# Routing between an MLP and its experts on one core: keep plane, probabilities, extra TensorE work, 128-column one-hot products and nested optional tiles

### What does this kernel compute?

```python
# x [4, 576, 512]; w_gate [512, 8]; w_local [512, 1]; w1 [8, 512, 1024]; w2 [8, 1024, 512]
logits = einsum('bsd,de->bse', x, w_gate)
local_gate = sigmoid(einsum('bsd,de->bse', x, w_local))
for b, s:
    fresh_e = argmax(logits[b, s])
    e = fresh_e if s == 0 or local_gate[b, s] < 0.5 else prev_e
    prev_e = e
    p = softmax(logits[b, s])
    out[b, s] = p[e] * (relu(x[b, s] @ w1[e]) @ w2[e])
```

### What does the change do?

- The last two of the five row blocks of the last batch (`LEFT_ROWS`: four transposes and a copy each) are taken out of the MLP's task order and run after the routing's transposes.
- The keep plane is turned into its own PSUM tile as soon as it is made, and ScalarE copies it ahead of the exponentials; only the fresh plane is turned after `choice_ready`.
- The probabilities' reduce, add, reciprocal and multiply move from ahead of the scans to gaps behind them.
- `hi_hot` and `low_hot` compare with the int32 numbers directly; two casts are gone. `lane_no` comes after `hi_hot`.
- Both one-hot products have 128 columns (before: 26 and 52).
- `numbers` and `gather_at` come ahead of the reduction of the probabilities.
- TensorE runs transposes of the identity, whose results are not used, at seven places: 12, 4, 8, 20, 14, 8 and 14 of them.
- The first turn of x and ScalarE's first copy no longer wait for `tables`.
- The three branches for tiles 19 to 24 are nested on every engine, and TensorE reads the last tile's weight address ahead of tile 0.

```diff
# tensor and scalar of attention_and_mlp, in the task loop
-            fill = FILL[n]
+            fill = [t for t in FILL[n] if t not in LEFT_ROWS]   # the last two tasks
# tiles_in_pairs (and the same in gpsimd)
-        for t in range(LEAST + 1, TILES, 2):
-            with eng.If(end > t):
+        with ExitStack() as longer:
+            for t in range(LEAST + 1, TILES, 2):
+                longer.enter_context(eng.If(end > t))
                 tile(t, 1)
                 tile(t + 1, 0)
# tensor of experts
+        def keep_busy(to, count):
+            for _ in range(count):
+                nc.tensor.transpose(to[:, 0:P], ident[:], ident[:])
-        pe.wait_ge(choice_ready, 1)
         pe.wait_ge(keep_made, 1)
         for i in range(NT):
-            last = nc.tensor.transpose(p_up[0:2 * BE, i * P:(i + 1) * P], fresh_keep[:, i], ident[:])
+            last = nc.tensor.transpose(p_turn[0:BE, i * P:(i + 1) * P], fresh_keep[:, i, BE:2 * BE], ident[:])
+        last.then_inc(keep_turned, 1)
+        pe.wait_ge(choice_ready, 1)
+        for i in range(NT):
+            last = nc.tensor.transpose(p_up[0:BE, i * P:(i + 1) * P], fresh_keep[:, i, 0:BE], ident[:])
         last.then_inc(choice_turned, 1)
+        for n in range(2):
+            first_weights.turn_left_row(n)
+        keep_busy(p_x, 12)
...
+        keep_busy(p_x, 4)          # behind the totals
...
+        keep_busy(p_x, 8)          # behind the starts
...
+        keep_busy(p_x, 20)         # behind rows_ready
-                last = nc.tensor.matmul(p_turn[:, 512:512 + TPAD], low_hot[:, n], moved_row[:, n], ...)
+                last = nc.tensor.matmul(p_turn[:, 512:512 + P], low_hot[:, n], moved_row[:, n * TPAD:n * TPAD + P], ...)
         last.then_inc(numbers_ready, 1)
+        keep_busy(p_x, 14)
         pe.wait_ge(prob_ready, 1)
...
-            last = nc.tensor.matmul(p_down[:, 0, 0:2 * TPAD], low_hot[:, n], moved_prob[:, n].rearrange("p t k -> p (t k)"), ...)
+            last = nc.tensor.matmul(p_down[:, 0, 0:P], low_hot[:, n], moved_prob[:, 2 * n * TPAD:2 * n * TPAD + P], ...)
         last.then_inc(table_ready, 1)
-        pe.wait_ge(tables, 1)
...
         turn_x(0, 0)
+        keep_busy(p_down[:, 1], 8)
+        pe.wait_ge(tables, 1)
...
             turn_hidden(t)
+            if t == 0:
+                keep_busy(p_down[:, 1], 14)
+        weights_at_end = weights_of(pe.value_load(last_tile[0:1, 0:1], ...))
         end = tiles_in_pairs(pe, tile)
-        down(end, 0, *weights_of(end))
+        down(end, 0, *weights_at_end)
# scalar of experts
+        act.wait_ge(keep_turned, 1)
+        nc.scalar.copy(kept[:], p_turn[0:BE, 0:S]).then_inc(kept_copied, 1)
         act.wait_ge(shifted, 1)
         nc.scalar.activation(prob[:], a8[:], ACT.Exp).then_inc(exp_ready, 1)
-        act.wait_ge(choice_turned, 1)
-        nc.scalar.copy(kept[:], p_up[BE:2 * BE, 0:S]).then_inc(kept_copied, 1)
+        for n in range(2):
+            first_weights.copy_left_row(n)
...
+        x_part(0)
         act.wait_ge(tables, 1)
-        x_part(0)
# vector of experts: exp_ready's wait, reduce and add now behind the scans, the
# reciprocal behind tiles_counted, the multiply behind ends; then
+        v.memset(moved_row[:, N * TPAD:].bitcast(F32), 0.0)
+        v.memset(moved_prob[:, 2 * N * TPAD:].bitcast(F32), 0.0)
         dve.wait_ge(slots_turned, 1)
...
-        v.tensor_copy(lane_f[:], lane_no[:])
-        link(v.tensor_copy(tile_f[:], at_tile[:]))
-        link(v.tensor_tensor(hi_hot[:], tile_no..., tile_f..., ALU.is_equal))
+        v.tensor_tensor(hi_hot[:], tile_no..., at_tile..., ALU.is_equal).then_inc(hi_made, 1)
+        v.tensor_scalar(lane_no[:], slot_no[:], P - 1, None, ALU.bitwise_and).then_inc(hi_made, 1)
...
+        dve.wait_ge(numbers_ready, 1)
+        link(v.tensor_copy(numbers[:], p_turn[:, 512:512 + TILES]))
+        v.tensor_scalar(gather_at[:], numbers[:], -1.0, 0.0, ALU.add, ALU.max).then_inc(gather_ready, 1)
         link(v.tensor_reduce(c1[:], own[:], AX.X, ALU.add))
         link(v.tensor_copy(prob_of[:, :, 0], c1[:]))
         link(v.tensor_tensor(prob_of[:, :, 1], c1[:], prob_of[:, :, 0].bitcast(F32), ALU.subtract))
-        dve.wait_ge(numbers_ready, 1)
-        ...
         v.tensor_tensor(moved_prob..., hi_hot..., prob_of..., ALU.mult).then_inc(prob_ready, 1)
```

More of the change, by code:

```diff
@@ L138 @@
 SPARE = 80
+LEFT_ROWS = range(len(TASKS) - 2, len(TASKS))
 def attention_and_mlp(nc, ctx, keep, A, first_weights):
@@ L765, in tensor, with left_row @@
                 task(t)
+        def left_row(n):
+            task(LEFT_ROWS[n])
+        first_weights.turn_left_row = left_row
     def scalar(act):
@@ L888, in scalar @@
             p, j, _, _ = place(n)
-            fill = FILL[n]
+            fill = [t for t in FILL[n] if t not in LEFT_ROWS]
             if ALONE + 2 <= n + 1 < NBLK:
@@ L913, in scalar, with left_row @@
                 task(t)
+        def left_row(n):
+            task(LEFT_ROWS[n])
+        first_weights.copy_left_row = left_row
     def vector(dve):
@@ L1081, in experts @@
     hi_hot = early("hi_hot", [P, N, TPAD])
-    moved_row = early("moved_row", [P, N, TPAD], F32R)
-    moved_prob = early("moved_prob", [P, N, TPAD, 2], F32R)
+    moved_row = early("moved_row", [P, N * TPAD + P], F32R)
+    moved_prob = early("moved_prob", [P, N * 2 * TPAD + P], F32R)
     a8 = early("a8", [P, N, E])
@@ L1094, in experts @@
     at_tile = early("at_tile", [P, N], I32)
-    lane_f = early("lane_f", [P, N])
-    tile_f = early("tile_f", [P, N])
     prob_of = early("prob_of", [P, N, 2], F32R)
@@ L1136, in experts @@
     choice_ready = sem("choice_ready")
+    keep_turned = sem("keep_turned")
     choice_turned = sem("choice_turned")
@@ L1150, in experts @@
     prob_ready = sem("prob_ready")
+    turned_over = sem("turned_over")
+    hi_made = sem("hi_made")
+    prob_made = sem("prob_made")
     numbers_ready = sem("numbers_ready")
@@ L1299, in gpsimd @@
             scatter(t)
-        for t in range(LEAST + 1, TILES, 2):
-            with pool.If(end > t):
+        with ExitStack() as longer:
+            for t in range(LEAST + 1, TILES, 2):
+                longer.enter_context(pool.If(end > t))
                 scatter(t)
@@ L1317, in tensor @@
         nc.tensor.matmul(p_small[0:BE, 1:2], sooner[:], rank[:, S - 1:S], start=True, stop=True).then_inc(totals_ready, 1)
+        keep_busy(p_x, 4)
         pe.wait_ge(tiles_counted, 1)
         nc.tensor.matmul(p_small[0:BE, 2:3], lesser[:], small[:, 20:21], start=True, stop=True).then_inc(starts_ready, 1)
+        keep_busy(p_x, 8)
         pe.wait_ge(slots_ready, 1)
         pe.wait_ge(slot_made, 1)
+        pe.wait_ge(kept_copied, 1)
         for i in range(NT):
@@ L1332, in tensor @@
             for n in range(part * N // HOT_PARTS, (part + 1) * N // HOT_PARTS):
-                last = nc.tensor.matmul(p_turn[:, 512:512 + TPAD], low_hot[:, n], moved_row[:, n], start=(n == 0), stop=(n == N - 1))
+                last = nc.tensor.matmul(p_turn[:, 512:512 + P], low_hot[:, n], moved_row[:, n * TPAD:n * TPAD + P], start=(n == 0), stop=(n == N - 1))
         last.then_inc(numbers_ready, 1)
+        keep_busy(p_x, 14)
         pe.wait_ge(prob_ready, 1)
@@ L1337, in tensor @@
         for n in range(N):
-            last = nc.tensor.matmul(p_down[:, 0, 0:2 * TPAD], low_hot[:, n], moved_prob[:, n].rearrange("p t k -> p (t k)"), start=(n == 0), stop=(n == N - 1))
+            last = nc.tensor.matmul(p_down[:, 0, 0:P], low_hot[:, n], moved_prob[:, 2 * n * TPAD:2 * n * TPAD + P], start=(n == 0), stop=(n == N - 1))
         last.then_inc(table_ready, 1)
-        pe.wait_ge(tables, 1)
         def turn_x(t, j):
@@ L1395, in tile @@
             turn_hidden(t)
+            if t == 0:
+                keep_busy(p_down[:, 1], 14)
+        weights_at_end = weights_of(pe.value_load(last_tile[0:1, 0:1], min_val=LEAST, max_val=TILES - 1))
         end = tiles_in_pairs(pe, tile)
-        down(end, 0, *weights_of(end))
+        down(end, 0, *weights_at_end)
     def scalar(act):
+        act.wait_ge(keep_turned, 1)
+        nc.scalar.copy(kept[:], p_turn[0:BE, 0:S]).then_inc(kept_copied, 1)
         act.wait_ge(shifted, 1)
         nc.scalar.activation(prob[:], a8[:], ACT.Exp).then_inc(exp_ready, 1)
-        act.wait_ge(choice_turned, 1)
-        nc.scalar.copy(kept[:], p_up[BE:2 * BE, 0:S]).then_inc(kept_copied, 1)
+        for n in range(2):
+            first_weights.copy_left_row(n)
         def upper_pieces(expert, pieces, at_w):
@@ L1467, in vector @@
                         c3[:].rearrange("p (b i) -> p b i", b=B)[:, :, :, None].to_broadcast([P, B, NT, E]), ALU.mult).then_inc(choice_ready, 1)
[L1469 to L1473, removed]
         dve.wait_ge(choice_turned, 1)
@@ L1478, in vector @@
         v.tensor_tensor_scan(rank[:], won[:], won[:], 0.0, ALU.add, ALU.max).then_inc(counted, 1)
+        dve.wait_ge(exp_ready, 1)
+        link(v.tensor_reduce(c1[:], prob[:], AX.X, ALU.add))
```

(29 more changed lines are left out.)

### Where does the old version spend its time?

How to read it: one execution, slowest core, us unless ns; L and a number is a source line. 1 busy time by engine, 2 the same in 40 slices (tenths; PEclk the granted TensorE clock), 3 DMA queues, 4 the chain that set the end, 5 groups by cost and what they waited for, 6 DMA issues and landing times.

```text
span 1119.4 us, 19936 instructions
## 1 busy us (share of the span) xinstructions
PE 1052.2 (94%) x7054; PEld 917.3 (82%) x7055; DVE 512.8 (46%) x1000; ACT 469.2 (42%) x894; POOL 367.9 (33%) x340
## 2 busy tenths in 40 slices
PE   6999899999889999988999998999869999999995
PEld 5766889999679999967999996999757887887784
DVE  4665544545444454545445452222463543335731
ACT  5776534444554443455444343122213442334620
POOL 4455122643403264340326422378110121111111
PEclk9999999999999999999999999999959999999998
DMA  7887051614434361543325113331254533245510
GB/s 165 194 184 186 20 138 46 169 60 118 145 74 95 93 166 49 128 139 80 80 86 144 49 37 120 122 132 39 71 179 142 187 122 124 72 154 185 183 42 31
DMA packets 110649, 127.26 MB, mean 114 GB/s; under 512 B 67213, under 2 KB 67213, under 8 KB 110544
## 3 DMA queue, kind: packets, MB, share of 16 engines
q1 hardware_dynamic: 104480, 114.54, 36.0%
q0 software_dynamic: 3520, 10.75, 3.0%
q10 hardware_dynamic: 2544, 0.59, 0.2%
HBM read 87.90 MB, written 10.22 MB: 88 GB/s over the span
## 4 chain that ended last, share of the span: by engine, by line
PE 85%; ACT 4%; DVE 3%; DMA 3%; issue 3%; SPq 1%; POOL 1%; POOLq 0%; ACTq 0%; DVEq 0%
PE mlp_banks L696 18%; PE mlp_banks L688 18%; PE p_down L1353 11%; PE p_up L1353 8%; PE aux L646 7%; PE score_banks L622 6%; PE score_banks L629 6%; DMA xg<-mlp_rows,gather_at 2%; PE p_turn L1373 1%; PE aux L589 1%; PE p_x L1346 1%; DMA mlp_rows<-z_rows 1%; ACT et_first L814 1%; DVE stat L928 1%; PE mlp_banks L671 1%
## 5 line engine op out<-in xcount | busy, mean ns | idle before, releaser
L788 ACT ACTIVATE ex<-score_banks,stat 128x576 f32<-128x576 f32 x132 | 97.8, 741 | 178.0 <-DVE stat L928 178.0
L468 POOL CAST w_hi<-stage 128x1024 fp32r<-128x1024 f32 x64 | 66.6, 1041 | 288.2 <-PE mlp_banks L688 240.8
L688 PE MATMUL mlp_banks<-u_hi,w_hi 128*128 128x320 f32 (+1 forms) x512 | 157.0, 307 | 3.7 <-ACT u_hi L837 3.3
L696 PE MATMUL mlp_banks<-hid_hi,w_hi 128*128 128x320 f32 (+1 forms) x512 | 158.5, 310 | 0.9 <-DVE hid_lo L976 0.9
L937 DVE SCALAR_TENSOR_TENSOR ex<-score_banks,stat,ex 128x576 f32<-128x576 f32 x132 | 107.7, 816 | 106.6 <-ACT stat L792 105.7
L473 POOL TENSOR_TENSOR w_lo<-stage,w_hi 128x1024 fp32r<-128x1024 f32 (+1 forms) x70 | 154.0, 2202 | 4.8
L688 PE MATMUL mlp_banks<-u_hi,w_lo 128*128 128x320 f32 (+1 forms) x512 | 151.3, 296 | 0.0
L696 PE MATMUL mlp_banks<-hid_lo,w_hi 128*128 128x320 f32 (+1 forms) x512 | 151.3, 296 | 0.0
L696 PE MATMUL mlp_banks<-hid_hi,w_lo 128*128 128x320 f32 (+1 forms) x512 | 151.3, 296 | 0.0
L688 PE MATMUL mlp_banks<-u_lo,w_hi 128*128 128x320 f32 (+1 forms) x512 | 151.3, 295 | 0.0
L1353 PE MATMUL p_down<-weights,hid_upper 128*128 x336 | 111.9, 404 | 5.7 <-issue 5.7
(11 more groups left out here) (231 smaller groups left out, 1950.4 us busy)
## 6 DMA issues: line engine op xcount, KB each, us to landing
stage<-in_moe_w_ch SPq DMA_DIRECT2D x64, 512.0 KB, 3.7
w_raw<-in_moe_w SPq DMA_DIRECT2D x64, 512.0 KB, 5.2
q_tiles<-q_parts SPq DMA_DIRECT2D x30, 320.0 KB, 4.3
q_tiles<-q_parts SPq DMA_DIRECT2D x60, 160.0 KB, 4.2
k_tiles<-k_parts SPq DMA_DIRECT2D x60, 144.0 KB, 3.5
raw_q<-in_q SPq DMA_DIRECT2D x32, 128.0 KB, 3.2
raw_v<-in_v SPq DMA_DIRECT2D x32, 128.0 KB, 2.8
raw_k<-in_k SPq DMA_DIRECT2D x28, 128.0 KB, 2.7
```

The source lines that it names most:

```text
L468: nc.gpsimd.tensor_copy(w_hi[:, n % RING], stage[:, n % 2]).then_inc(w_upper, 1)
L688: last = nc.tensor.matmul(bank[:, 0:w], ch1(a, g, d, c), of[:, d, cols], start=(d == 0 and n == 0), stop=(d == KC - 1 and n == 2))
L696: last = nc.tensor.matmul(bank[:, 0:w], ch2(a, g, q, c), of[:, q, 0:w], start=(q == 0 and n == 0), stop=(q == QUARTER - 1 and n == 2))
L788: nc.scalar.activation(ex_of(n), score_of(n), ACT.Exp, bias=stat[:, n % 4, 0:1], scale=-1.0).then_inc(exp_done, 1)
```

### What were the times without the change?

| what | before |
|---|---|
| median of 3 executions (lowest to highest) | 1121.52 us (1120.58 to 1122.43) |
| profiled execution, its own time | 1121.17 us |
| its span | 1119.4 us |
| mean granted TensorE clock | 0.982 |
| TensorE matmul busy | 1052.2 us (94%) |
| VectorE / ScalarE / GpSimd busy | 512.8 / 469.2 / 367.9 us |
| last gate columns ready (VectorE, L991) | 804.03 us |
| first matmul of the first tile | 832.56 us |
| down product of a middle tile, 24 matmuls of 512 columns | 5.59 us |
| up product, a stretch of 24 matmuls on the chain | 5.58 us |
| 8 transposes of 128x128 (L1373) in a middle tile | 0.87 us |
| last down product ends | 1112.69 us |

### Did it help?

The edit saved 0.73% of the run time.

The changed kernel takes 1113.69 us (median; 1112.26 to 1116.82) and the kernel before, timed again beside it, 1121.82 us (1120.58 to 1125.63). The ratio is 0.9927 with a 95% interval of 0.9914 to 0.9941: 8.2 us gained, 6.6 to 9.6. The forecast was 1113.2 us.

A forecast was written before the change was run, and what follows sets the result against it. The prediction took a chain of small VectorE and TensorE steps in the routing, and TensorE's own program at the end, as bounds. Gains of 3.4 us (routing, first tiles) and 4.9 (end) made 8.3, so 1113.2 us, between 1109 and 1117.5.

The forecast's parts named there:

- The scans start sooner, 1.8 us: Routing: the four probability steps and the keep plane's copy leave the chain ahead of the scans; some 1.8 us gained.
- casts and memsets, 0.2: Routing: casts gone and memsets added nearly cancel, with 0.2 us gained.
- Both one-hot products gain by the clock, 1.8 and 1.5 us: Routing: if added transposes hold full clock, the first product ends 1.8 us sooner, the second some 1.5 us.
- The probability reduction gives 0.7 us back: Routing: the reduction, moved behind the first one-hot product, loses 0.7 us of the gain.
- The gather and the additional register loads become the last wait, 1.5 us back: Ahead of tile 0: the gather and TensorE's extra register loads become the last wait, losing 1.5 us.
- The first up product, 7.32 to 5.8 us: First tile: this product shrinks from 7.32 us towards 5.8, gaining 1.5 us.
- The 14 transposes after tile 0 cost 1.2 us: Behind tile 0: these transposes stand ahead of register loads whose gap is 1.77 us, and cost 1.2 us.
- The gap at the end, 3 us: Before the last down product: 3.34 us of skipped branches and register loads; one skip and no loads saves some 3 us.
- With a short idle time TensorE keeps its clock, 1.9 us for the last down product: End: TensorE idles too briefly to lose its clock; the product goes from 7.52 to 5.6 us, 1.9 us gained.
- The way to slower: 128 columns at half clock would cost 0.11 us more a matmul: One-hot products: clock not held, 40 matmuls cost 4.4 us more, nesting saves nothing; about 1125 us; slower had chance 0.04.

### Why the time came out as forecast, and the shares did not

The main cause of the gain is TensorE's clock, which the 80 added transposes, whose results nobody uses, keep at its upper level for most of the routing. With the whole change but for them the kernel took 1120.83 us against 1121.91 (ratio 0.9983, interval 0.9968 to 0.9998); with them it took 1113.69 against 1121.82 (0.9927, 0.9914 to 0.9941). So the rest of the change is worth 1.9 us by itself, the whole 8.2, and the idle gap at the end is 0.23 us either way. Between these two profiles the transposes gave 2.6 us from the gates to tile 0, 1.5 in the first up product and 1.6 in the last down product, and cost 0.5 behind tile 0; 2.0 us more lie ahead of the gates, where both kernels run the same program. Put into the kernel before and nothing else, the transposes took it from 1122.21 to 1117.82 us (0.9955, 0.9933 to 0.9977); 1.8 us of that is a gap at the end that became shorter for another reason (below).

The mean granted clock bears this out in every execution and not only in the profiled ones: 0.976 to 0.985 in all 58 of the experiments without the transposes, those of the kernel before among them, 0.985 to 0.991 in the 20 with transposes and narrow one-hot products, and 0.991 to 0.995 in the 16 with both transposes and wide products. Which of the seven places of the transposes matter, and whether fewer would do, was not tried.

*The total.* The forecast was 1113.2 us, within half a microsecond of 1113.69. It was a sum of 3.4 us in the routing and the first tiles and 4.9 at the end. The two profiles show 2.95 and 4.77. The two sums were near, but terms within them missed both ways, and the experiments show that part of the causes were others. That the total came within half a microsecond is partly luck: the last down product, 1.7 us of it, was slow again in four of the six kernels with the same short gap ahead of it.

*The scans start sooner, 1.8 us; casts and memsets, 0.2.* Right, though the second came out at twice its size. From the last gate columns to the first scan it was 4.86 us and is 3.19, 1.67 gained, and from the end of the second scan to `low_hot` 5.99 and 5.53, 0.46 gained.

*Both one-hot products gain by the clock, 1.8 and 1.5 us.* Right in direction; 0.9 and 2.0 measured. The first, fed by VectorE, ended 4.42 us after `low_hot` began (5.34 before); it fell short in part because the clock fell to 0.50 in the middle of it, from about 819.2 to 822.6 us. With the branches side by side the clock fell only as this product ended, and it ended 3.87 us after `low_hot` began, so the fall explains 0.55 of the 0.9 us that are missing. The second ran in 2.45 us in place of 4.48. The assumption that the transposes hold full clock was wrong for those 3.4 us. In the trace TensorE was busy all of the two microseconds before the fall; it had been idle for 0.8 us ahead of them, from 816.2 to 817.0 us. What the fall goes by is not shown.

*The probability reduction gives 0.7 us back.* Right: from one product to the other it is 2.48 us where it was 1.81.

*The gather and the additional register loads become the last wait, 1.5 us back.* The mechanism is right, the term too small: from the end of the second product to the first matmul of tile 0 it is 5.78 us where it was 3.32, 2.5 us back. TensorE waits for the gather until 826.55 us, and then its sequencer reads six values in place of three. The rows of two of the three places it reads from show what one costs (form, count, shortest/median/longest ns, first and last start):

```profile
L1430 PEldq TENSOR_LOAD <-last_tile x1: 490/490/490, 826.6 to 826.6; - x1
...
L1388 PEldq TENSOR_LOAD <-weights_at x2: 297/303/309, 828.4 to 830.3; - x2
L1388 PEldq FUSED_REGOPS  x2: 146/148/151, 828.8 to 830.7; - x2
```

About 0.6 us a value with the register operations behind it and the time between. With the three loads of the last tile put back to the end of the program, tile 0 started 24.40 us after the gates, not 26.58, and the end lost nothing: the kernel took 1112.21 us (ratio 0.9924 to its kernel before). The Trainium skill ("Runtime: NRT & Kernel Launch", section "Instruction fetch mechanics") gives about 200 ns a register for this instruction, where it reads from HBM; here, reading from SBUF, it took 297 to 490 ns, and for this case the measurement decides.

*The first up product, 7.32 to 5.8 us.* 5.86 in that execution, but it is not steady: with the transposes it took 5.86, 6.11, 6.51, 7.26 and 8.33 us in the profiles of five kernels, without them 7.32, 7.40 and 8.28. In the 7.26 and 8.33 the clock had fallen in or before the idle time of 2.6 to 2.7 us that the register loads leave ahead of it; in the 6.11 and 6.51 it had fallen 2 to 3 us ahead of the product, while TensorE ran transposes, and came back within its first 1.4 us.

*The 14 transposes after tile 0 cost 1.2 us.* Mis-sized: 0.5. They take 1.53 us, and the gap of register loads behind them is 0.79 us in place of 1.77, as the sequencer reads ahead while the transposes run.

*The gap at the end, 3 us.* Right in size (3.34 to 0.23), but not the sum that it was taken for. It was forecast as the whole cost of two branches and two loads; the sequencer's records show 3.57 and 3.36 us for the two branches past tiles that do not run and 1.35 for the loads, 8.3 us, of which 5.6 were hidden under earlier work, so that 2.7 of them stood in the gap. For that reason either half of the edit was enough in the changed kernel: with the branches side by side again and only the loads early the gap stayed at 0.23 us, and with the loads late and only the nesting too. The Trainium skill ("Advanced Engine Details and Errata", section "Control Flow Timing") puts a compare-and-branch at about 108 ns; the one into the next tiles took 94 to 101, so the trace agrees for that one alone; the others took 0.38 us twice and 3.36 to 4.65 else. In each of these long ones the profile has a packet on a DMA queue for instructions, within 1.5 us of the branch's start (two packets in the 4.64 and the 4.65), and in the two short ones it has none. That fits the Trainium skill ("Runtime: NRT & Kernel Launch", section "Instruction fetch mechanics"), by which a taken branch to code outside the fetched window waits for a transfer of it. A packet is done some 2 us or more before its branch is, so what fills the rest is not shown. The two side-by-side branches went from 3.57 and 3.36 us to 0.38 and 4.65 when the 80 transposes, which stand far ahead of them, were added and nothing else. That points to where the code lies; it is argued and not shown, as no run moved the code alone.

*With a short idle time TensorE keeps its clock, 1.9 us for the last down product.* This step fails, though the profiled execution shows the 1.66 us. In all but one of the seven kernels that were changed in some way, TensorE was idle ahead of that product for the same 2.6 us, and it took 5.86 and 5.88 us in two of their profiles and 7.18 to 7.42 in four. With the end changed alone the product took 7.18, and the kernel gained nothing that can be measured (1121.54 against 1121.91, ratio 0.9994, 0.9979 to 1.0009): in its profile, the slowest of its ten executions, the gap gained 3.1 us and the last product 0.3, the loads ahead of tile 0 cost 1.9, the first up product 1.0, and the second one 1.5, because the clock fell to 0.50 again from about 848.2 to 851.6 us. What decides whether the clock is still up in the last product stays open; shorter idle time alone does not.

*The way to slower: 128 columns at half clock would cost 0.11 us more a matmul.* Wrong, and the run without the transposes shows it: 20 matmuls of 128 columns took 4.54 and 4.53 us at half clock, against 4.46 and 4.48 for 26 and 52 columns. At this size and clock the columns do not set the pace. The width even helps to hold the clock: with nothing but the products narrow again, the mean granted clock was 0.985 to 0.991 in ten executions, against 0.991 to 0.995 in the 16 with wide ones. The gain was 2.4 us smaller, but with overlapping intervals, so the worth in time is not shown.

### What carries over to other kernels?

A stage of small dependent steps can be paying for TensorE's lower clock in every product, and in the first large product behind it: look at the granted clock of each stretch, and try useless transposes into a free PSUM bank while TensorE waits. If the products there are narrow, columns that nobody reads may help to hold the clock as well: here they cost nothing at the lower one, though what they brought in time was not clear of the noise. Register loads and branches are work of the sequencer; move them to where it is ahead of the matmuls, not to the front of a stage that waits on its first matmul, and count a branch past much unused code in microseconds. When a forecast total comes true, take the parts out one by one all the same: here one term of 1.7 us was there in the profile, and in kernels with the same short gap it mostly was not. The mean granted clock of all executions is worth a look beside the one profile: it settled here what one profile each did not.

### What did the runs show of the hardware?

- The granted clock fell to 0.50 and came back (819.2 to 822.6 us) while TensorE was busy 1.00 of every microsecond from 818 to 825 us. The last microsecond with an idle stretch in it was 816 to 817, busy 0.23.
- A branch past unused code cost TensorE's sequencer 3.36 to 4.65 us, with one or two packets on a DMA queue for instructions, and 0.38 in two cases, without any; those past the same tiles took 45 ns on ScalarE and 56 on VectorE in the profiles of five of the kernels.
- One-hot matmuls of 26, 52 and 128 columns behind a 128x128 weight load all took 0.22 to 0.23 us each at half clock.
